# Routing arithmetic in slots instead of tiles, and a block end without GpSimd's drain, in a fused attention and two-mixture kernel

## Chip, cores and metric

The program runs on one core of a Trainium2 chip. The metric is the device time of one execution in microseconds (us); less is better.

## What is computed

Chunked attention over 2304 tokens of width 512, then two mixtures of eight experts one after the other. In each, every token goes to the expert with the largest logit. The second mixture has a capacity for each expert (576), and a token beyond it gives a row of zeros.

```python
x = attention(q, k, v)                              # chunks of 64, rows (2304, 512)
# first mixture
e_idx = np.argmax(x @ w_gate, axis=1)
out[mask] = gate_w[mask] * eom[mask, e] * (np.maximum(x[mask] @ w1[e], 0) @ w2[e])
# second mixture, on the rows of the first
for i in range(N):
    e = expert_idx[i]
    if counts[e] < capacity:
        disp[e, counts[e]] = x[i]; pos[i] = counts[e]; counts[e] += 1; keep[i] = True
...
out[i] = gate_w[i] * y[expert_idx[i], pos[i]]       # kept tokens only, zeros otherwise
```

## The kernel before

The instruction stream of each engine is written out by hand, with semaphores between them; no scheduler stands in between. It has three stages.

**Attention** goes over 18 tiles of 128 tokens in a software pipeline. Beside it each tile's logits for the first mixture are computed; the last thing that VectorE (DVE) does for a tile is to copy them out (L746).

**Routing** runs once for each mixture (`m` is 0 or 1) and gives each token a slot. The slots of an expert are consecutive and begin on a multiple of 128, so that a tile of 128 slots has one expert. It is one long chain of small VectorE instructions. `link(...)` issues an instruction with an increment of `r_step` and lets VectorE wait for it, so no two of them overlap. The steps, by line:

- L776 to L785: largest logit, one-hot row of its expert, running count over the tiles.
- TensorE (PE) adds up over the 128 partitions: the rank of each token in its expert (`ranks`) and the number of tokens of each expert (`counts`).
- L794 to L798: `count`, `share`, `ntiles` (count in tiles, rounded up by adding and taking away a large constant), `ends_f` (a running sum over the experts) and `starts`.
- L799 to L805: slot of each token, one more than its number. For `m` = 1, L802 and L803 push dropped tokens 4096 tiles away.
- L806 to L808: the slot's tile (`tile_b`) and the place in it (`pos_b`).
- L815 to L819: one-hot matrices. PE multiplies them (L1121), which puts the token numbers in the order of the slots; L831 writes the list for the first gather and raises `index_ready`.
- L840 to L867: which expert each tile has, and a table that paces the weight loads. The last of it raises `routed`.

**The tiles of a mixture**: GpSimd (POOL) gathers 128 rows by an indirect DMA (L524), PE turns them (L1148), VectorE splits them into a high and a low part (`xTh` L894, `xTl` L896), PE multiplies with the expert's weights in three passes (L1153 to L1155), and POOL scatters the result (L555). Loads of the weights come on the sync engine's (SP) queue into a ring, are rounded on ScalarE (ACT) and completed by POOL (L460).

For `m` = 1 the first gather reads what the first mixture's last scatters wrote, so POOL waits for two things ahead of it:

```python
                pool.wait_ge(index_ready, m + 1)
                if m == 1:
                    pool.wait_ge(y_out[0], total * 16)
                gather_first(0)
```

**The end.** SP waits until the last scatter has landed (L427). All engine streams stand in one `nc.Block()` (L340). At its end, which the profile puts on L56, every engine drains, four of them signal a barrier, POOL waits for the four after its own drain and then releases them all.

Of the kernel before, what the change touches and what calls it, by code (L numbers as in the profile page):

```python
# [6 lines left out]
BF16 = mybir.dt.bfloat16  # L7
F32R = mybir.dt.float32r
I32 = mybir.dt.int32
ALU = mybir.AluOpType  # L10
# [3 lines left out]
P = 128  # L14
# [9 lines left out]
def build(nc, q, k, v, wg1, wog1, w1a, w2a, wg2, wg2_cols, w1b, w2b, cap, out):  # L24
# [12 lines left out]
    NH2 = NT // 2  # L37
    ROUND = 1.5 * 2 ** 23

    DC = D // P  # L40
# [15 lines left out]
    with ctx:  # L56
        def sb(name, shape, dt=F32):
            return ctx.enter_context(nc.sbuf_tensor(name, shape, dt))
# [12 lines left out]
        iota_i = sb("iota_i", [P, P], I32)  # L71
        iota_f = sb("iota_f", [P, NTAB])
        token_i = sb("token_i", [P, 2, NT], I32)
# [8 lines left out]
        cap_i = sb("cap_i", [P, 2], I32)  # L82
        cap_f = sb("cap_f", [P, 1])

# [14 lines left out]
        slot = sb("slot", [P, NT])  # L99
        whole = sb("whole", [P, NT])  # L100
        tile_b = sb("tile_b", [P, NT], BF16)
        pos_b = sb("pos_b", [P, NT], BF16)
        count = sb("count", [P, E])
        share = sb("share", [P, E])
        ntiles = sb("ntiles", [P, E])
        ends_f = sb("ends_f", [P, E])
        starts = sb("starts", [P, E])
        slot_n = sb("slot_n", [P, NTAB])
# [57 lines left out]
        own = sb("own", [P, E, NT])  # L166
        over = sb("over", [P, E, NT])
        ranks = sb("ranks", [P, E, NT])
# [170 lines left out]

        block = ctx.enter_context(nc.Block())  # L340

# [89 lines left out]
        def _(pool):  # L431
# [56 lines left out]
            for m in range(2):  # L488
# [30 lines left out]
                def gather_first(g):  # L519
                    if reached(g, 1):  # L520
                        pool.wait_ge(g_in[m], g * 16)
                        pool.wait_ge(xT_done[m], g)
                    stand_alone(pool)
                    nc.gpsimd.indirect_dma_start(xg[:, 0:src.shape[1]], None, src,  # L524
                                                 bass.IndirectOffsetOnAxis(ap=gather_at[m][:, g:g + 1], axis=0),
                                                 bounds_check=N - 1, oob_is_err=False).then_inc(g_in[m], 16)

                if m == 0:
                    for u in range(XS):
                        pool.wait_ge(x_out[u], 16 * (NT // XS))  # L530
                    pool.wait_ge(lg2_zero, 16)
                pool.wait_ge(index_ready, m + 1)
                if m == 1:
                    pool.wait_ge(y_out[0], total * 16)
                gather_first(0)
                if m == 1:
# [163 lines left out]
        def _(dve):  # L700
            dve.wait_ge(s_const, 2)
            nc.vector.tensor_copy(iota_f[:, :], iota_i[:, 0:NTAB])
            nc.vector.tensor_copy(iota_b[:, :, :], iota_i[:, :].unsqueeze(2).to_broadcast([P, P, NH2]))
# [46 lines left out]
            def link(instruction):  # L750

                steps[0] += 1
                instruction.then_inc(r_step, 1)
                dve.wait_ge(r_step, steps[0])
# [7 lines left out]
            def over_tokens(x):  # L762
                return x[:, :].unsqueeze(2).to_broadcast([P, E, NT])

            dve.wait_ge(s_tables, 1)
            for m in range(2):

                if m == 0:
                    dve.wait_ge(lg_here, NT)
                else:  # L770
                    dve.wait_ge(lg2_in, 16)
                lg = logits[:, :, 0:E]
                if m == 1:
# [18 lines left out]
                counts = ps_rank[:, E * NT:E * NT + E]  # L792
                most = float(N) if m == 0 else cap_f[:, 0:1]
                link(nc.vector.tensor_scalar(count[:, :], counts, most, 1.0, ALU.min, ALU.max))  # L794
                link(nc.vector.tensor_scalar(share[:, :], count[:, :], (P - 1) / 2, 1.0 / P, ALU.add, ALU.mult))
                link(nc.vector.tensor_scalar(ntiles[:, :], share[:, :], ROUND, -ROUND, ALU.add, ALU.add))
                link(nc.vector.tensor_tensor_scan(ends_f[:, :], ones[:, 0:E], ntiles[:, :], 0.0, ALU.mult, ALU.add))
                link(nc.vector.tensor_tensor(starts[:, :], ends_f[:, :], ntiles[:, :], ALU.subtract))  # L798
                link(nc.vector.scalar_tensor_tensor(out=chosen[:, :, :], in0=over_tokens(starts), scalar=float(P),  # L799
                                                    in1=ranks, op0=ALU.mult, op1=ALU.add))  # L800
                if m == 1:
                    link(nc.vector.tensor_scalar(over[:, :, :], ranks, cap_f[:, 0:1], float(SKIP * P), ALU.is_ge, ALU.mult))  # L802
                    link(nc.vector.tensor_tensor(chosen[:, :, :], chosen[:, :, :], over[:, :, :], ALU.add))  # L803
                link(nc.vector.tensor_tensor(chosen[:, :, :], chosen[:, :, :], onehot[:, :, :], ALU.mult))
                link(nc.vector.tensor_reduce(slot[:, :], te(chosen[:, :, :]), AX.X, ALU.add))  # L805
                link(nc.vector.tensor_scalar(whole[:, :], slot[:, :], 1.0 / P, -63.75 / P, ALU.mult, ALU.add))  # L806
                link(nc.vector.tensor_scalar(tile_b[:, :], whole[:, :], ROUND, -ROUND, ALU.add, ALU.add))
                link(nc.vector.scalar_tensor_tensor(out=pos_b[:, :], in0=tile_b[:, :], scalar=-float(P),  # L808
                                                    in1=slot[:, :], op0=ALU.mult, op1=ALU.add))

                def tokens(x, k, n):
                    return x[:, k * NH2:(k + 1) * NH2].unsqueeze(1).to_broadcast([P, n, NH2])

                for k in range(2):
                    link(nc.vector.tensor_tensor(in_tile[:, k], iota_b[:, 0:NTAB, :], tokens(tile_b, k, NTAB), ALU.is_equal))  # L815
                    link(nc.vector.tensor_tensor(
                        at_tile[:, k], in_tile[:, k].unsqueeze(1).to_broadcast([P, NV, NTAB, NH2]),
                        values[:, :, k * NH2:(k + 1) * NH2].unsqueeze(2).to_broadcast([P, NV, NTAB, NH2]), ALU.mult))
                    nc.vector.tensor_tensor(at_pos[:, k], iota_b[:, :, :], tokens(pos_b, k, P), ALU.is_equal).then_inc(at_ready, 1)  # L819

                dve.wait_ge(gsum_ready, m + 1)
                nc.vector.reciprocal(gate[:, :], gsum[:, :]).then_inc(gate_whole, 1)
                link(nc.vector.tensor_copy(ends[m][:, 0:E], ends_f[:, :]))
                link(nc.vector.tensor_scalar_add(ends[m][:, E:E + 1], ends_f[:, E - 1:E], -float(E)))
                link(nc.vector.tensor_tensor(table_f[:, :, :], iota_f[:, :].unsqueeze(2).to_broadcast([P, NTAB, E]),
                                             ends_f[:, :].unsqueeze(1).to_broadcast([P, NTAB, E]), ALU.is_ge))

# [34 lines left out]
                if m == 0:  # L862
                    dve.wait_ge(s_w, 48)
                    link(nc.vector.tensor_copy(cap_f[:, :], cap_i[:, 0:1]))
                link(nc.vector.tensor_scalar(padding[:, :], slot_n[:, :], 0.0, float(SKIP), ALU.is_equal, ALU.mult))
# [413 lines left out]
```

## Time and profile before

| what | us |
|---|---|
| median of 3 runs | 676.22 |
| lowest and highest | 675.75 and 681.22 |
| profiled execution, its own time | 675.84 |
| span of that execution, first to last instruction | 674.1 |

The profiled execution's time is 1.7 us more than its span; that lies outside of the program's own instructions. Durations below are from this execution, which is 0.4 us faster than the median.

### The profile page before, as it was taken

Reading aid. Unit: us, or ns where it says so; the run is one execution under the profiler, and the core shown is the slowest. Engines: PE = TensorE matmul, PEld = TensorE weight load, DVE = VectorE, ACT = ScalarE, POOL = GpSimd, SP = SyncE. Lnnn points to the kernel's source line nnn. Section 1 sums busy time; section 2 is a strip of 40 time slices with the busy share of each in tenths; the row PEclk is TensorE's granted clock in tenths of the full one; section 3 lists DMA queues with packets and bytes.
Section 4 is the critical chain, followed back from the end, with each engine's and each line's share of the span. In section 5 each row is a group of like instructions: output and inputs, shape, how many; then the busy total and the mean of one; then the engine's idle time right before and its main releaser. Section 6 shows DMA issues by size and latency. Waiting matters only on the chain.

```text
span 674.1 us, 14880 instructions
## 1 busy us (share of the span) xinstructions
PE 603.4 (90%) x4126; PEld 490.6 (73%) x4127; DVE 440.2 (65%) x1014; ACT 186.0 (28%) x241; POOL 403.9 (60%) x274
## 2 busy tenths in 40 slices
PE   4888855999999999999999479999999999999593
PEld 3677734788888888888887357888888888888382
DVE  3988856478979998978989645444443545443331
ACT  2677942112330222323332200022024200233220
POOL 1112672675796749789968613573477671669961
PEclk9999985999999999999999559999999999999797
DMA  9999973496565325575654511542454451346610
GB/s 212 249 251 282 286 236 109 142 352 229 161 234 179 127 102 198 167 226 195 207 197 149 153 33 36 168 152 62 153 159 148 174 166 37 124 154 210 220 53 34
DMA packets 81997, 113.33 MB, mean 168 GB/s; under 512 B 30553, under 2 KB 48985, under 8 KB 81840
## 3 DMA queue, kind: packets, MB, share of 16 engines
q1 hardware_dynamic: 67616, 86.00, 41.7%
q0 software_dynamic: 7840, 24.64, 10.6%
q10 hardware_dynamic: 6512, 2.30, 1.3%
q8 instruction: 19, 0.31, 0.2%
q14 instruction: 10, 0.08, 0.0%
HBM read 94.05 MB, written 20.08 MB: 169 GB/s over the span
## 4 chain that ended last, share of the span: by engine, by line
PE 74%; DVE 11%; issue 5%; DMA 3%; ACT 2%; POOL 2%; POOLq 1%; ACTq 0%; DVEq 0%; SPq 0%
PE b L1153 21%; PE b L1155 20%; PE b L1154 20%; PE b L1175 5%; PE b L1069 3%; PE b L1148 2%; POOL wl L460 2%; DVE kT L730 2%; DVE qT L728 2%; DMA out<-y,sidx 1%; PE b L1057 1%; DVE xrow L741 1%; DMA qin<-in_q 1%; ACT wh L662 1%; DMA xg<-x,gather_at 1%
## 5 line engine op out<-in xcount | busy, mean ns | idle before, releaser
L460 POOL TENSOR_TENSOR wl<-ring,wh (+1 forms) x128 | 302.5, 2394 | 35.3 <-ACT wh L662 26.8
L662 ACT CAST wh<-ring 128x1024 f32 (+1 forms) x112 | 113.1, 1048 | 395.1 <-PE b L1155 296.8
L1153 PE MATMUL b<-wh,xTh 128*128 x320 | 131.8, 412 | 5.8 <-DVE xTl L896 4.0
L1153 PE MATMUL b<-wh,hTh 128*128 x320 | 130.8, 409 | 1.2 <-DVE hTl L911 1.2
L1155 PE MATMUL b<-wl,xTh 128*128 x320 | 128.3, 401 | 0.0
L1154 PE MATMUL b<-wh,xTl 128*128 x320 | 128.1, 400 | 0.0
L1154 PE MATMUL b<-wh,hTl 128*128 x320 | 127.3, 398 | 0.0
L1155 PE MATMUL b<-wl,hTh 128*128 x320 | 127.3, 398 | 0.0
L965 DVE SCALAR_TENSOR_TENSOR unread<-b,gates,wg_rows 128x512 f32<-128x512 f32 x144 | 99.3, 744 | 0.0
L881 DVE TENSOR_SCALAR h<-b 128x512 f32<-128x512 f32 x80 | 55.4, 696 | 57.5 <-PE b L1155 56.2
L920 DVE TENSOR_SCALAR sidx<-b 128x1 int32 (+1 forms) x38 | 6.2, 164 | 114.0 <-PE b L1155 60.2
L1153 PEld LDWEIGHTS b<-wh,xTh 128*128 128x128 f32 x320 | 61.3, 192 | 20.2 <-issue 7.0
L1155 PEld LDWEIGHTS b<-wl,xTh 128*128 128x128 f32 x320 | 61.0, 191 | 14.9
L1155 PEld LDWEIGHTS b<-wl,hTh 128*128 128x128 f32 x320 | 60.6, 189 | 15.1
L1153 PEld LDWEIGHTS b<-wh,hTh 128*128 128x128 f32 x320 | 60.7, 190 | 14.8 <-issue 1.6
L1154 PEld LDWEIGHTS b<-wh,xTl 128*128 128x128 f32 x320 | 61.4, 192 | 13.0
L547 POOL DMA_INDIRECT xg<-x,gidx x34 | 34.8, 1022 | 59.8 <-DVE gidx L886 52.6
L1154 PEld LDWEIGHTS b<-wh,hTl 128*128 128x128 f32 x320 | 60.8, 190 | 13.2
L905 DVE CAST hTh<-b 128x512 fp32r<-128x512 f32 x80 | 51.5, 683 | 10.4 <-PE b L1175 8.4
L911 DVE TENSOR_TENSOR hTl<-b,hTh 128x512 fp32r<-128x512 f32 x80 | 51.3, 681 | 0.1
L464 POOL DMA_DIRECT2D x<-xrow x18 | 10.1, 561 | 60.7 <-DVE xrow L741 60.7
L555 POOL DMA_INDIRECT out<-y,sidx x20 | 20.2, 1008 | 39.9 <-DVE y L924 38.1
(170 smaller groups left out, 640.6 us busy)
## 6 DMA issues: line engine op xcount, KB each, us to landing
ring<-in_moe_w SPq DMA_DIRECT2D x128, 512.0 KB, 3.5
vin<-in_v SPq DMA_DIRECT2D x72, 64.0 KB, 4.1
x<-xrow POOLq DMA_DIRECT2D x18, 256.0 KB, 4.8
out<-zeros SPq DMA_DIRECT2D x18, 256.0 KB, 3.4
qin<-in_q SPq DMA_DIRECT2D x6, 512.0 KB, 5.8
kin<-in_k SPq DMA_DIRECT2D x6, 512.0 KB, 5.8
wg_rows<-in_moe_w_gate ACTq DMA_DIRECT2D x1, 2048.0 KB, 7.4
qin<-in_q SPq DMA_DIRECT2D x2, 384.0 KB, 4.4
```

The source lines that it names most:

```text
L460: nc.gpsimd.tensor_tensor(low, src, high.bitcast(F32), ALU.subtract).then_inc(wl_here, 1)
L547: nc.gpsimd.indirect_dma_start(xg[:, 0:src.shape[1]], None, src, bass.IndirectOffsetOnAxis(ap=gidx[:, 0:1], axis=0), bounds_check=N - 1, o ...
L662: nc.scalar.copy(dst, ring[:, i % RING]).then_inc(wh_here, 1)
L881: nc.vector.tensor_scalar_max(h[:, cols], ps_h[:, cols], 0.0).then_inc((h0_here, h1_here)[half][m], 1)
L905: nc.vector.tensor_copy(hTh[:, chunks, :], ps_hT[:, half * BANK:(half + 1) * BANK].rearrange("p (c t) -> p c t", t=P)).then_inc((hTh0_here ...
L911: nc.vector.tensor_tensor(hTl[:, chunks, :], ps_hT[:, half * BANK:(half + 1) * BANK].rearrange("p (c t) -> p c t", t=P), hTh[:, chunks, :] ...
L965: nc.vector.scalar_tensor_tensor(out=unread[:, e % 2], in0=result_bank(dve, j), scalar=at(gates[m], j), in1=wg2_rows[:, e, :], op0=ALU.mul ...
L1069: last = nc.tensor.transpose(b01[:, e * BANK + g * P:e * BANK + (g + 1) * P], src[:, n // 2 % QS, g, e].rearrange("p w d -> p (w d)"), ide ...
L1153: nc.tensor.matmul(dst, high, weights(wh, *wt), start=start, stop=False)
L1154: nc.tensor.matmul(dst, low, weights(wh, *wt), start=False, stop=False)
L1155: return nc.tensor.matmul(dst, high, weights(wl, *wt), start=False, stop=stop)
L1175: last = nc.tensor.transpose(ps_hT[:, c * P:(c + 1) * P], h[:, c * P:(c + 1) * P], ident[:, :])
```

## The change

Three things are changed.

**Routing.** Sizes are kept in slots instead of tiles. Adding the constant 128 x 1.5 x 2^23 rounds a number to a multiple of 128, so one instruction (`full`) gives the rounded size of an expert with the constant still in it, and the running sum takes the constant off again (`slots_to`, shifted by one place, so that it holds starts and ends). That replaces `share`, `ntiles` and `starts`. The tile of a slot comes from one such rounding, without `whole`. For `m` = 1 one instruction makes a mask of the kept tokens (`order`) in place of L802 and L803; a dropped token gets slot 0 and so tile zero, while real tiles are numbered from one in the new table `tile_no`. `tile_no` is made once, ahead of the routing of `m` = 0. Two small memsets stand at the program's start, and one more instruction (a lower bound on the capacity) at the end of the first routing.

**POOL's waits** ahead of the first gather of `m` = 1 have changed places.

```diff
-        block = ctx.enter_context(nc.Block())
+        block = ctx.enter_context(nc.Block(no_gpsimd_drain=True))
...
-                pool.wait_ge(index_ready, m + 1)
                 if m == 1:
                     pool.wait_ge(y_out[0], total * 16)
+                pool.wait_ge(index_ready, m + 1)
                 gather_first(0)
...
-            nc.vector.tensor_copy(iota_f[:, :], iota_i[:, 0:NTAB])
+            nc.vector.tensor_scalar_mul(slots_f[:, :], iota_i[:, 0:NTAB], float(P))
+            nc.vector.memset(to_tiles[:, :], TO_TILES)
+            nc.vector.memset(slots_to[:, 0:1], 0.0)
...
                 if m == 0:
+                    link(nc.vector.tensor_scalar(tile_no[:, :, :], iota_i[:, 0:NTAB].unsqueeze(2).to_broadcast([P, NTAB, NH2]),
+                                                 float(P), float(P), ALU.mult, ALU.add))
                     dve.wait_ge(lg_here, NT)
...
-                most = float(N) if m == 0 else cap_f[:, 0:1]
-                link(nc.vector.tensor_scalar(count[:, :], counts, most, 1.0, ALU.min, ALU.max))
-                link(nc.vector.tensor_scalar(share[:, :], count[:, :], (P - 1) / 2, 1.0 / P, ALU.add, ALU.mult))
-                link(nc.vector.tensor_scalar(ntiles[:, :], share[:, :], ROUND, -ROUND, ALU.add, ALU.add))
-                link(nc.vector.tensor_tensor_scan(ends_f[:, :], ones[:, 0:E], ntiles[:, :], 0.0, ALU.mult, ALU.add))
-                link(nc.vector.tensor_tensor(starts[:, :], ends_f[:, :], ntiles[:, :], ALU.subtract))
-                link(nc.vector.scalar_tensor_tensor(out=chosen[:, :, :], in0=over_tokens(starts), scalar=float(P),
-                                                    in1=ranks, op0=ALU.mult, op1=ALU.add))
+                most = float(N) if m == 0 else cap_f[:, 1:2]
+                link(nc.vector.tensor_scalar(count[:, :], counts, 1.0, most, ALU.max, ALU.min))
+                link(nc.vector.tensor_scalar(full[:, :], count[:, :], (P - 1) / 2, TO_TILES, ALU.add, ALU.add))
+                link(nc.vector.tensor_tensor_scan(slots_to[:, 1:E + 1], full[:, :], to_tiles[:, :], 0.0, ALU.add, ALU.subtract))
+                link(nc.vector.scalar_tensor_tensor(out=chosen[:, :, :], in0=over_tokens(slots_to[:, 0:E]), scalar=P - 63.75,
+                                                    in1=ranks, op0=ALU.add, op1=ALU.add))
+                kept = onehot
                 if m == 1:
-                    link(nc.vector.tensor_scalar(over[:, :, :], ranks, cap_f[:, 0:1], float(SKIP * P), ALU.is_ge, ALU.mult))
-                    link(nc.vector.tensor_tensor(chosen[:, :, :], chosen[:, :, :], over[:, :, :], ALU.add))
-                link(nc.vector.tensor_tensor(chosen[:, :, :], chosen[:, :, :], onehot[:, :, :], ALU.mult))
+                    kept = order
+                    link(nc.vector.scalar_tensor_tensor(out=order[:, :, :], in0=ranks, scalar=cap_f[:, 0:1],
+                                                        in1=onehot[:, :, :], op0=ALU.is_lt, op1=ALU.mult))
+                link(nc.vector.tensor_tensor(chosen[:, :, :], chosen[:, :, :], kept[:, :, :], ALU.mult))
                 link(nc.vector.tensor_reduce(slot[:, :], te(chosen[:, :, :]), AX.X, ALU.add))
-                link(nc.vector.tensor_scalar(whole[:, :], slot[:, :], 1.0 / P, -63.75 / P, ALU.mult, ALU.add))
-                link(nc.vector.tensor_scalar(tile_b[:, :], whole[:, :], ROUND, -ROUND, ALU.add, ALU.add))
-                link(nc.vector.scalar_tensor_tensor(out=pos_b[:, :], in0=tile_b[:, :], scalar=-float(P),
-                                                    in1=slot[:, :], op0=ALU.mult, op1=ALU.add))
+                link(nc.vector.tensor_scalar(tile_b[:, :], slot[:, :], TO_TILES, -TO_TILES, ALU.add, ALU.add))
+                link(nc.vector.scalar_tensor_tensor(out=pos_b[:, :], in0=slot[:, :], scalar=63.75,
+                                                    in1=tile_b[:, :], op0=ALU.add, op1=ALU.subtract))
...
-                link(nc.vector.tensor_copy(ends[m][:, 0:E], ends_f[:, :]))
-                link(nc.vector.tensor_scalar_add(ends[m][:, E:E + 1], ends_f[:, E - 1:E], -float(E)))
+                link(nc.vector.tensor_scalar_mul(ends[m][:, 0:E], slots_to[:, 1:E + 1], 1.0 / P))
+                link(nc.vector.tensor_scalar(ends[m][:, E:E + 1], slots_to[:, E:E + 1], 1.0 / P, -float(E), ALU.mult, ALU.add))
...
                 if m == 0:
                     dve.wait_ge(s_w, 48)
-                    link(nc.vector.tensor_copy(cap_f[:, :], cap_i[:, 0:1]))
+                    link(nc.vector.tensor_copy(cap_f[:, 0:1], cap_i[:, 0:1]))
+                    link(nc.vector.tensor_scalar_max(cap_f[:, 1:2], cap_f[:, 0:1], 1.0))
```

VectorE, routing of the second mixture, from the counts to the slot's tile and place, before (a name left of the arrow is what is written):

```order
L794 TENSOR_SCALAR count<-b,cap_f 128x8
L795 TENSOR_SCALAR share<-count 128x8
L796 TENSOR_SCALAR ntiles<-share 128x8
L797 SCALAR_TENSOR_TENSOR ends_f<-ones,ntiles 128x8
L798 TENSOR_TENSOR starts<-ends_f,ntiles 128x8
L799 SCALAR_TENSOR_TENSOR chosen<-starts,b 128x144
L802 TENSOR_SCALAR over<-b,cap_f 128x144
L803 TENSOR_TENSOR chosen<-chosen,over 128x144
L804 TENSOR_TENSOR chosen<-chosen,onehot 128x144
L805 TENSOR_REDUCE slot<-chosen 128x18
L806 TENSOR_SCALAR whole<-slot 128x18
L807 TENSOR_SCALAR tile_b<-whole 128x18
```

The same place of VectorE's stream after the change:

```order
L797 TENSOR_SCALAR count<-b,cap_f 128x8
L798 TENSOR_SCALAR full<-count 128x8
L799 SCALAR_TENSOR_TENSOR slots_to<-full,to_tiles 128x8
L800 SCALAR_TENSOR_TENSOR chosen<-slots_to,b 128x144
L805 SCALAR_TENSOR_TENSOR order<-b,cap_f,onehot 128x144
L807 TENSOR_TENSOR chosen<-chosen,order 128x144
L808 TENSOR_REDUCE slot<-chosen 128x18
L809 TENSOR_SCALAR tile_b<-slot 128x18
```

Twelve rows have become eight; three of the four that are gone work on 8 or 18 columns, one on 144. In the first mixture the same three small ones go, and the 144-column mask isn't there in either kernel.

POOL, ahead of the first gather of the second mixture, with the semaphores that each row waits for, before:

```order
L517 TENSOR_TENSOR part<-rest,part 128x18 [waits g_step]
L534 ISA [waits index_ready]
L524 DMA xg<-x,gather_at 128x520 [waits y_out0]
```

And after:

```order
L516 TENSOR_TENSOR part<-rest,part 128x18 [waits g_step]
L532 ISA
L523 DMA xg<-x,gather_at 128x520 [waits y_out0,index_ready]
```

The row between the two is the register work for the wait on `y_out0`; it stood behind the wait for `index_ready` and now stands ahead of it.

## Rows read from the trace of the kernel before

**Rows 1.** Page: the span, and the chain that ended last, by engine.

```profile
span 674.1 us, 14880 instructions
...
PE 74%; DVE 11%; issue 5%; DMA 3%; ACT 2%; POOL 2%; POOLq 1%; ACTq 0%; DVEq 0%; SPq 0%
```

**Rows 2.** Stretches: length, busy us by engine, granted clock (PEclk), DMA share, GB/s.

```profile
115.40:119.50 4.10, 4.03 (x10) 3.20 (x11) 0.00 (x0) 0.00 (x0) 0.00 (x0) 0.50 0.97 406
...
397.10:402.80 5.70, 5.63 (x13) 4.46 (x14) 0.11 (x1) 0.00 (x0) 0.23 (x1) 0.50 0.19 50
402.80:631.50 228.70, 223.00 (x1068) 181.47 (x1066) 103.71 (x189) 43.02 (x43) 139.84 (x79) 1.00 0.42 137
631.50:641.70 10.20, 7.13 (x18) 5.49 (x19) 5.85 (x11) 1.04 (x1) 8.96 (x5) 0.50 0.62 214
```

**Rows 3.** Line L56, the block's end: duration ns, first and last start us.

```profile
L56 POOLq EVENT_SEMAPHORE  x2: 17/17/17, 674.0 to 674.0; - x2
...
L56 POOLq DRAIN  x1: 9287/9287/9287, 664.6 to 664.6; - x1
L56 SPq DRAIN  x1: 13/13/13, 667.7 to 667.7; - x1
```

**Rows 4.** Line L301: the end of SP's wait for the last scatter, same columns.

```profile
L301 SPq EVENT_SEMAPHORE  x1: 17/17/17, 667.6 to 667.6; - x1
```

**Rows 5.** Timeline of DVE, first routing: start us, us, instruction.

```profile
96.78 0.17 DVE L746 COPY logits<-b 128x16 f32<-128x16 f32 x1 [1.89 <-PE b L1105]
97.06 0.30 DVE L776 TENSOR_REDUCE lmax<-logits 128x18 f32<-128x144 f32 x1
...
100.03 0.17 DVE L795 TENSOR_SCALAR share<-count 128x8 f32<-128x8 f32 x1
100.24 0.17 DVE L796 TENSOR_SCALAR ntiles<-share 128x8 f32<-128x8 f32 x1
...
100.65 0.19 DVE L798 TENSOR_TENSOR starts<-ends_f,ntiles 128x8 f32<-128x8 f32 x1
100.88 0.30 DVE L799 SCALAR_TENSOR_TENSOR chosen<-starts,b 128x144 f32<-128x144 f32 x1
...
102.07 0.18 DVE L806 TENSOR_SCALAR whole<-slot 128x18 f32<-128x18 f32 x1
102.28 0.18 DVE L807 TENSOR_SCALAR tile_b<-whole 128x18 bf16<-128x18 f32 x1
```

**Rows 6.** Timeline of DVE, program start.

```profile
3.29 0.18 DVE L702 CAST iota_f<-iota_i 128x28 f32<-128x28 int32 x1 [3.29 <-POOL restart L447]
3.38 0.75 DVE L703 CAST iota_b<-iota_i 128x1152 bf16<-128x1152 int32 x1
```

**Rows 7.** Timeline of DVE and PE, end of the first routing.

```profile
112.09 0.15 DVE L864 CAST cap_f<-cap_i 128x1 f32<-128x1 int32 x1
...
112.17 1.12 PE L1148 MATMUL b<-ident,xg 128*128 128x128 f32 x4 [0.92 <-DMA xg<-x,gather_at]
...
113.72 0.69 DVE L894 CAST xTh<-b 128x512 fp32r<-128x512 f32 x1 [0.81 <-PE b L1148]
```

**Rows 8.** Timeline of DVE, second routing, the capacity.

```profile
382.60 0.37 DVE L802 TENSOR_SCALAR over<-b,cap_f 128x144 f32<-128x144 f32 x1
383.01 0.31 DVE L803 TENSOR_TENSOR chosen<-chosen,over 128x144 f32<-128x144 f32 x1
383.35 0.31 DVE L804 TENSOR_TENSOR chosen<-chosen,onehot 128x144 f32<-128x144 f32 x1
```

**Rows 9.** Chain that ended last, second routing: start us, us, what.

```profile
389.79 0.05 POOLq L534
...
389.88 0.02 POOLq L301
...
390.77 3.40 DMA xg<-x,gather_at
...
395.44 0.70 DVE xTh L894
```

More of the change, by code:

```diff
@@ L38, in build @@
     ROUND = 1.5 * 2 ** 23
+    TO_TILES = float(P) * ROUND
     DC = D // P
@@ L71, in build @@
         iota_i = sb("iota_i", [P, P], I32)
-        iota_f = sb("iota_f", [P, NTAB])
+        slots_f = sb("slots_f", [P, NTAB])
         token_i = sb("token_i", [P, 2, NT], I32)
@@ L82, in build @@
         cap_i = sb("cap_i", [P, 2], I32)
-        cap_f = sb("cap_f", [P, 1])
+        cap_f = sb("cap_f", [P, 2])
         smax = sb("smax", [P, 2, G])
@@ L99, in build @@
         slot = sb("slot", [P, NT])
-        whole = sb("whole", [P, NT])
         tile_b = sb("tile_b", [P, NT], BF16)
@@ L103, in build @@
         count = sb("count", [P, E])
[L104 to L107, printed above, removed]
+        full = sb("full", [P, E])
+        to_tiles = sb("to_tiles", [P, E])
+        slots_to = sb("slots_to", [P, E + 1])
         slot_n = sb("slot_n", [P, NTAB])
@@ L166, in build @@
         own = sb("own", [P, E, NT])
-        over = sb("over", [P, E, NT])
+        tile_no = sb("tile_no", [P, NTAB, NH2], BF16)
         ranks = sb("ranks", [P, E, NT])
@@ L762, in over_tokens @@
             def over_tokens(x):
-                return x[:, :].unsqueeze(2).to_broadcast([P, E, NT])
+                return x.unsqueeze(2).to_broadcast([P, E, NT])
             dve.wait_ge(s_tables, 1)
@@ L814, in _ @@
                 for k in range(2):
-                    link(nc.vector.tensor_tensor(in_tile[:, k], iota_b[:, 0:NTAB, :], tokens(tile_b, k, NTAB), ALU.is_equal))
+                    link(nc.vector.tensor_tensor(in_tile[:, k], tile_no[:, :, :], tokens(tile_b, k, NTAB), ALU.is_equal))
                     link(nc.vector.tensor_tensor(
@@ L822, in _ @@
                 nc.vector.reciprocal(gate[:, :], gsum[:, :]).then_inc(gate_whole, 1)
-                link(nc.vector.tensor_copy(ends[m][:, 0:E], ends_f[:, :]))
-                link(nc.vector.tensor_scalar_add(ends[m][:, E:E + 1], ends_f[:, E - 1:E], -float(E)))
-                link(nc.vector.tensor_tensor(table_f[:, :, :], iota_f[:, :].unsqueeze(2).to_broadcast([P, NTAB, E]),
-                                             ends_f[:, :].unsqueeze(1).to_broadcast([P, NTAB, E]), ALU.is_ge))
+                link(nc.vector.tensor_scalar_mul(ends[m][:, 0:E], slots_to[:, 1:E + 1], 1.0 / P))
+                link(nc.vector.tensor_scalar(ends[m][:, E:E + 1], slots_to[:, E:E + 1], 1.0 / P, -float(E), ALU.mult, ALU.add))
+                link(nc.vector.tensor_tensor(table_f[:, :, :], slots_f[:, :].unsqueeze(2).to_broadcast([P, NTAB, E]),
+                                             slots_to[:, 1:E + 1].unsqueeze(1).to_broadcast([P, NTAB, E]), ALU.is_ge))
                 dve.wait_ge(slot_done, m + 1)
```

## Prediction, made before the changed kernel had run

> **What bounds the kernel now.** I read the page first: of the chain that ended last, 74% is TensorE and 11% VectorE [rows 1]. Between the two routings and after them TensorE is fed almost without a gap (223.0 us busy of 228.7) [rows 2], so the edits of the routing can't make a mixture shorter; they can only let it begin earlier. What begins earlier ends earlier there, because the weight loads, the casts and the scatters all wait for TensorE or for each other and move along with it. The places to look at are therefore three: the two routings, in which TensorE waits for VectorE, and the end, in which everything waits for one engine.
>
> The end comes first, since it is the largest. In the rows of the block's end [rows 3] the reader is to see that GpSimd's drain runs from 664.6 for 9.3 us, to 673.9, while SP, which has seen the last scatter land at 667.6 [rows 4], drained at 667.7. For the last 6.2 us before 673.9 nothing in the program is going on but this drain. GpSimd's two barrier instructions come at 674.0, right behind it, and the span ends at 674.1 [rows 1].
>
> Then the timeline of VectorE in the routings, read from start to start, since each instruction there waits for the one before: a small one (8 or 18 columns) lasts 0.17 to 0.19 us and the next starts 0.20 to 0.23 us after it [rows 5].
>
> **The block's end.** With the drain gone, the last to arrive at the barrier is SP, at 667.7. It now signals by an instruction of its own, where the drain did it; I take 0.1 us for it, since GpSimd's two barrier instructions, both at 674.0, are less than that apart [rows 3], and 0.2 us from there to the end of the span, as before from 673.9 to 674.1. The program's end comes at 668.0, **6.1 us earlier**. GpSimd itself has issued its scatter long before. The drains of the other four engines stay; none of them ends later than SP's.
>
> Nothing in the trace shows what this drain does in its 9.3 us, so its price outside of the block is open. From the one side, all of the 6.1 us are saved. From the other, the work is done by somebody else after the program's last instruction, and the saving is nothing, or less than nothing (rivals, below). I take the first: the scatter's landing, the only thing that the output needs, is waited for by SP and is over at 667.6.
>
> **First routing.** Three small steps go: `share` to `ntiles` 0.21, `starts` to `chosen` 0.23, `whole` to `tile_b` 0.21, together 0.65 us [rows 5]. Two come in. `tile_no` stands behind the last copy of the logits and ahead of the largest logit on VectorE, and no work covers it: the stream is in order, and VectorE has nothing else there. It reads 252 elements of 32-bit integers spread out as `iota_b` is made; between the casts of 28 elements (0.18) and 1152 elements (0.75) that gives 0.29 us [rows 6]. `lmax` started 0.28 us after the logits' copy [rows 5]; with `tile_no` starting at that copy's end (0.17) and ending 0.29 later, plus 0.03 for the link, it starts 0.49 after: 0.21 us later. Bounds: 0.17 if it starts while the copy is still ending, 0.37 if it goes at the pace of the 144-column instructions (0.30, [rows 5]), which would be about 0.42 for 252. The second is the bound on the capacity: `cap_f` lasts 0.15 and takes a step of 0.2 us [rows 7], so 0.20 more at the end of the chain. It stands behind `index_ready`, so the gather doesn't see it, but `routed` does, and the split of the first rows (`xTh`) waits for both. In the first routing it was VectorE that came last: TensorE had turned the rows at 113.3 (112.17 + 1.12), and `xTh` began at 113.72 [rows 7]. So the sum there is VectorE's: 0.65 - 0.21 - 0.20 = **0.24 us** earlier, between 0.08 and 0.28. The two memsets at the start are free: VectorE is through with its tables before the first loads are turned, and they are two of the kind that takes less than the cast of 0.18 [rows 6]; without that cover they would cost some 0.2.
>
> **Second routing.** The same three steps, 0.65 us, and of the capacity's two steps (0.41 and 0.34, [rows 8]) one remains. The new mask reads the ranks and `cap_f` as L802 did, so I give it L802's step, 0.41; 0.34 are saved, or 0.41 if it takes the step of the plain 144-column instruction behind it. `tile_no` and `cap_f` aren't made again. The changed order of GpSimd's waits takes the register work (389.79 to 389.88, [rows 9]) off the way from `index_ready` to the gather: 0.09. Behind the wait for `y_out`, which now stands first, GpSimd has only this gather, which needs both; that wait was over at once when it came second (0.02 at 389.88, [rows 9]), so nothing new is held up. Behind `index_ready` come the gather (3.40), the turning and `xTh` at 395.44 [rows 9], all moved alike; the rest of VectorE's chain is shorter by the same 0.99. Sum 0.65 + 0.34 + 0.09 = **1.08 us**, between 0.9 and 1.15.
>
> **The sum.** 6.1 + 0.24 + 1.08 = 7.4. From the profiled execution's own time, 675.84 - 7.4 = **668.4**. That execution was 0.4 us faster than the median of the runs shown (676.22), and the forecast is made against its own time, so against that median the gain is 7.8.
>
> **The granted clock** spreads this. TensorE waits at half clock (0.50, 1.2 GHz) through both routings and keeps it for 4.1 us of full work behind the first and 5.7 behind the second [rows 2]; each us there does half of a us's work. If it rises at the same moment as now although the second mixture begins 1.3 us earlier, half of that, 0.65, is lost: 669.1. If it rises 4.1 us after the beginning there too, another 0.8 is won: 667.6. A third such stretch, 10.2 us with TensorE busy for 7.1 near the end [rows 2], can shift in the same way, by some 0.5 either way. That puts the forecast's own range at 666.8 to 669.6.
>
> **The rivals.** *The drain only moves.* Somebody after the program waits for what the drain waited for, and the end stays where it was but for the routing: 675.84 - 1.3 = 674.5. For it: the drain lasts 6.2 us beyond the landing of the scatter that it follows [rows 3, 4], so something goes on there, and the time of an execution is 1.7 us longer than its span, so something behind the program is counted. Against it: those 1.7 us leave little room for 6. The Trainium skill, in "Runtime: NRT & Kernel Launch", section on the preamble and postamble, has a barrier that waits for all engines (some 1.5 us) and resets behind every kernel, and "VectorE: DVE Perf Modes", section "The DRAIN you can't avoid", has drains of about 12 ns on all five engines there. By the first, if its barrier also met GpSimd's unfinished work, the sum would be 674.5; by the second those drains are too short to matter and it stays 668.4. No row here shows that stretch.
>
> *The drain is a fixed price, paid later.* It began at 664.6, beside the last scatter. If its 9.3 us are work of its own, and are done in series behind the barrier's release (668.0 - 1.3 = 666.7), the execution ends at 666.7 + 9.3 + 1.7 = 677.7: slower than before by 1.9. It decides as soon as more than 7.4 us of drain are left behind the barrier. Against it speaks that it takes both, a fixed price and somebody who pays it inside of the counted time.
>
> *The routing gives nothing*, because the start of the mixtures hangs on something beside VectorE (the weights' pieces, the clock): 675.84 - 6.1 = 669.7. For it: in the first routing the gain is a difference of three small terms. Against it: every step of the chain from `lmax` to the gather is VectorE's or TensorE's and follows the one before at once [rows 5, 9].
>
> **How the numbers follow.** Forecast 0.76, the drain only moves 0.13, routing gives nothing 0.07, fixed price paid later 0.04. The range 666.8 to 670.2 takes in the forecast with its clock and the routing without a gain, 0.83 less the tails, so about 8 in 10; the two cases of the moved drain are left out. About 1% (6.8 us) is what a measurement of this kernel can tell from no change. The forecast's 7.4 is close to it: within its range I give three in four to more than 1%, that is 0.57 in all. Slower by over 1% would need 683, beyond every case: 0.02. The rest, 0.41, is within 1%.
>
> **What would show it.** In the profile after: no drain of GpSimd at the block's end, SP's drain as the last before the barrier, and 0.3 us from it to the span's end; span near 666.7. Time less span is 1.7 again; if it is nearer to 8, the drain has moved. From `lmax` to the first gather's list 0.65 us less in the first routing and about 1.0 less in the second, `tile_no` at 0.29 us between logits and `lmax`, the mask at 0.37. The first product of the second mixture starts some 1.3 us earlier. The prediction is wrong if the time outside of the span grows, or if the clock's rise takes back or adds more than a us.

## The result, and the profile after

The changed kernel takes 669.53 us in the median of 6 runs (668.71 to 672.06), the kernel before beside it 676.24 (675.75 to 681.22). The ratio, taken over the runs and not from these two medians, is 0.9895, with a 95% interval of 0.9872 to 0.9918. The profiled execution took 668.71 with a span of 667.0, so the time outside of the span is 1.7 us as before. The forecast was 668.4.

The block's end, from the view of one line (duration in ns, first and last start in us), answers to [rows 3]:

```profile
L57 SPq EVENT_SEMAPHORE  x2: 17/17/17, 666.8 to 667.0; - x2
L57 POOLq EVENT_SEMAPHORE  x2: 17/17/17, 666.8 to 666.9; - x2
L57 ACTq DRAIN  x1: 3427/3427/3427, 644.1 to 644.1; - x1
L57 PEldq DRAIN  x1: 3077/3077/3077, 658.9 to 658.9; - x1
L57 DVEq DRAIN  x1: 780/780/780, 662.3 to 662.3; - x1
L57 SPq DRAIN  x1: 13/13/13, 666.7 to 666.7; - x1
```

GpSimd has no drain any more; these four are all that are left. SP sees the last scatter land at 666.7 (at 667.6 before, [rows 4]), and the program is over 0.3 us later. Before, it went on for 6.5 us. This difference, 6.2 us, is most of the 7.1 us by which the span is shorter.

The first routing on the timeline of VectorE (start us, us, instruction), against [rows 5, 7]:

```profile
96.84 0.17 DVE L747 COPY logits<-b 128x16 f32<-128x16 f32 x1 [1.68 <-PE b L1108]
96.94 0.28 DVE L770 TENSOR_SCALAR tile_no<-iota_i 128x252 bf16<-128x252 int32 x1
97.25 0.30 DVE L779 TENSOR_REDUCE lmax<-logits 128x18 f32<-128x144 f32 x1
...
107.15 0.18 DVE L833 TENSOR_SCALAR gather_at<-slot_n 128x28 int32<-128x28 f32 x1
...
111.95 0.15 DVE L867 TENSOR_SCALAR cap_f<-cap_f 128x1 f32<-128x1 f32 x1
...
113.58 0.69 DVE L897 CAST xTh<-b 128x512 fp32r<-128x512 f32 x1 [0.81 <-PE b L1151]
```

`tile_no` took 0.28 us, but began 0.10 after the copy and not at its end, so `lmax` starts 0.41 after the copy in place of 0.28. From the copy to `xTh` it is now 16.73 us, before 16.94.

The second routing, same view, against [rows 8]:

```profile
377.78 0.30 DVE L779 TENSOR_REDUCE lmax<-logits 128x18 f32<-128x144 f32 x1
...
379.33 0.31 DVE L786 TENSOR_TENSOR onehot<-order,least 128x144 bf16<-128x144 f32 x1
379.67 0.57 DVE L788 TENSOR_TENSOR_SCAN upto<-restart,onehot 128x144 bf16<-128x144 f32 x1
...
381.66 0.37 DVE L805 SCALAR_TENSOR_TENSOR order<-b,cap_f,onehot 128x144 f32<-128x144 f32 x1
382.06 0.31 DVE L807 TENSOR_TENSOR chosen<-chosen,order 128x144 f32<-128x144 f32 x1
...
388.09 0.18 DVE L833 TENSOR_SCALAR gather_at<-slot_n 128x28 int32<-128x28 f32 x1
...
393.89 0.69 DVE L897 CAST xTh<-b 128x512 fp32r<-128x512 f32 x1 [0.56 <-PE b L1151]
```

Three of the rows of the kernel before:

```profile
377.91 0.30 DVE L776 TENSOR_REDUCE lmax<-logits 128x18 f32<-128x144 f32 x1
...
379.45 0.50 DVE L783 TENSOR_TENSOR onehot<-order,least 128x144 bf16<-128x144 f32 x1
...
379.99 0.79 DVE L785 TENSOR_TENSOR_SCAN upto<-restart,onehot 128x144 bf16<-128x144 f32 x1
```

The new mask has L802's duration (0.37) and step (0.40). From `lmax` to `xTh` it is 16.1 us, before 17.5 (377.91 to 395.44). That is 1.4 us less, and more than the edits hold: the one-hot rows took 0.50 us before and 0.31 now, the running count 0.79 and 0.57, and neither of the two instructions was changed. Two executions are not enough to tell that apart; the table behind the experiments has thirteen.

The chain that ended last, same place, against [rows 9]:

```profile
393.14 0.20 DVE b L870
393.34 0.14 DVEq L304
...
393.52 0.19 DVEq L304
...
393.89 0.70 DVE xTh L897
```

In this execution VectorE's own chain is what ends last, where it was the gather and the turning before. It is last by less than 0.1 us (the turning ends at 393.7), and in the seven other profiles of the new routing the chain goes through the turning again; the part on the prediction comes back to this.

The stretches at half clock behind the first products (length, busy us, granted clock), against [rows 2]:

```profile
115.30:118.50 3.20, 3.17 (x8) 2.51 (x9) 0.00 (x0) 0.00 (x0) 0.00 (x0) 0.50 0.98 411
395.60:401.80 6.20, 6.17 (x15) 4.82 (x16) 0.65 (x1) 0.00 (x0) 0.11 (x1) 0.50 0.17 46
```

3.2 and 6.2 us in place of 4.1 and 5.7, so about 0.4 us less work is lost to half clock in the first and 0.3 more in the second.

### The profile page after: what moved, and what is told of

The parts are those of the page before. It is cut to its first block, busy times and chain, and to the rows that moved or that the text cites. A ratio compares the mean times of both kernels' runs of the same rounds, so it can differ in the third digit from the quotient of the medians.

```text
span 667.0 us, 14880 instructions
## 1 busy us (share of the span) xinstructions
PE 603.5 (90%) x4126; PEld 491.1 (74%) x4127; DVE 438.8 (66%) x1011; ACT 186.2 (28%) x241; POOL 404.7 (61%) x274
## 4 chain that ended last, share of the span: by engine, by line
PE 75%; DVE 11%; issue 5%; DMA 4%; ACT 2%; POOL 2%; POOLq 0%; ACTq 0%; DVEq 0%; SPq 0%
PE b L1156 21%; PE b L1157 21%; PE b L1158 20%; PE b L1178 5%; PE b L1072 3%; PE b L1151 2%; POOL wl L459 2%; DVE kT L731 2%; DMA out<-y,sidx 1%; DMA ring<-in_moe_w 1%; DVE qT L729 1%; PE b L1060 1%; DVE xrow L742 1%; ACT wh L661 1%; DMA qin<-in_q 1%
```

## The experiments

**The two halves.** One kernel has the block's end alone, the other the routing and the order of GpSimd's waits alone; the changed kernel ran beside them.

```diff
 e1, on the kernel before
-        block = ctx.enter_context(nc.Block())
+        block = ctx.enter_context(nc.Block(no_gpsimd_drain=True))
 e2, on the changed kernel
-        block = ctx.enter_context(nc.Block(no_gpsimd_drain=True))
+        block = ctx.enter_context(nc.Block())
```

> The kernel before with the block's end alone changed. Theory (the drain's time after the last scatter's landing was all exposed, and nobody pays it later): span 6.2 us shorter than before, ratio 0.991, time less span still 1.7 us. Rival (the drain moves behind the program): span 6.2 shorter, but time less span near 8 and ratio 1.000.

Measured: ratio 0.9901 (0.9874 to 0.9927), 670.5 against 676.67 us; time less span 1.7 us in each of the five runs. The theory holds: the drain is not paid later in the time that is counted. In its profile SP's drain is at 669.8 and the span ends at 670.1:

```profile
L56 POOLq EVENT_SEMAPHORE  x2: 17/17/17, 669.9 to 670.0; - x2
L56 SPq DRAIN  x1: 13/13/13, 669.8 to 669.8; - x1
```

> The changed kernel with GpSimd's drain put back. Theory (the routing's edits make the mixtures begin earlier by some 0.2 and 1.0 us, and the granted clock hands back up to half of that): ratio 0.998 to 0.999, that is 0.6 to 1.3 us. Rival (the 1.5 us by which the second mixture began earlier in the changed kernel's profile are all the change's): 1.5 us, 0.9978. From `lmax` to `xTh` in the second routing: theory 16.1 to 16.6 us, depending on what GpSimd does beside the one-hot rows; rival 16.1 again. The drain lasts 9.3 us again.

Measured: ratio 0.9989 (0.9974 to 1.0004), 13 runs, 676.56 against 676.67 us. The size that the theory gives is inside of the interval, and so is no gain; 1.5 us (0.9978) is inside too. In its profile the drain takes 9.3 us again, and the second routing 16.4 us from `lmax` to `xTh`, with the one-hot rows at 0.62. This execution lasted 681.04 us: the attention was over only at 102.92 (96.78 before, [rows 5]):

```profile
102.92 0.17 DVE L747 COPY logits<-b 128x16 f32<-128x16 f32 x1 [2.12 <-PE b L1108]
...
384.06 0.30 DVE L779 TENSOR_REDUCE lmax<-logits 128x18 f32<-128x144 f32 x1
...
400.43 0.69 DVE L897 CAST xTh<-b 128x512 fp32r<-128x512 f32 x1 [0.66 <-PE b L1151]
```

> The changed kernel as it is, beside the two halves on the same chip. Both theories: ratio 0.988 to 0.991. If the halves add up, its gain is that of the drain alone plus that of the routing alone, within 0.5 us; if its executions spread more than those before (668.7 to 672.1 against 675.8 to 678.2), the spread should also show here.

Measured: ratio 0.991 (0.9885 to 0.9935), 670.68 us (669.29 to 671.87). The halves' gains are 6.2 and 0.1 us in the medians, the whole's 6.0. They add up within the 0.5 us, but the routing's part can't be seen in times: the changed kernel is no faster here than the one with the block's end alone. The spread is not the change's either; the 17 runs of the kernel before beside it went from 674.94 to 679.66.

**What the drain is.** In this kernel GpSimd waits for the last landing before the block's end:

```diff
 e4, on the kernel before
                 else:
                     scatter(total - 1)
+                    pool.wait_ge(y_out[1], total * 16)
```

> The kernel before, with GpSimd waiting for the last scatter's landing ahead of the block's end, so that its drain begins some 3 us later. Theory A (the drain waits for something that ends 6.3 us after the landing): the drain takes 6.3 us and the span stays 674. Theory B (the drain is a fixed piece of work of some 8 to 9 us once the last descriptors are made): it takes 8 to 9.3 us, and the span is 2 to 3 us longer, 676 to 677. Theory C (it only waits for landings): under 0.2 us, span 668.

```profile
L56 SPq DRAIN  x1: 13/13/13, 667.4 to 667.4; - x1
L56 POOLq DRAIN  x1: 8083/8083/8083, 667.5 to 667.5; - x1
```

Theory B: 8.1 us, with everything landed and SP drained when it begins. In the kernel before, too, it lasted 8.1 us from the moment at which the last scatter's descriptors were made (664.85 + 0.97 = 665.8) to 673.9; the first 1.2 of its 9.3 us were that issue:

```profile
664.85 0.97 POOL L555 DMA_INDIRECT out<-y,sidx  x1 [3.51 <-DVE y L924]
```

So the drain does not wait for the scatter; it has work of its own. The span's end comes 13.7 us behind the last of L1153's matmuls, where it was 11.8: 1.9 us longer, a little under the 2 to 3 expected, since the drain starts 1.9 us after this execution's last descriptors (665.6 to 667.5).

Then two drains in a row:

```diff
 e5, on the kernel before
                 else:
                     scatter(total - 1)
+                    pool.drain()
```

> The kernel before with one more drain of GpSimd ahead of the block's own. Theory (a drain is a fixed piece of work of 8.1 us, whatever was done before): the first takes 9.3 us with the last descriptors in it, the second 8.1; from TensorE's last matmul to the end of the span 11.8 + 8.1 = 19.9 us. Rival (a drain settles once what the DMAs left): the second takes under 0.2 us as at the program's start, and the end stays at 11.8.

```profile
L597 POOLq DRAIN  x1: 9287/9287/9287, 669.8 to 669.8; - x1
...
L56 POOLq DRAIN  x1: 41/41/41, 679.1 to 679.1; - x1
```

The rival is right: the second takes 0.04 us, and the end stays at 11.9 us (like the 11.8 of the expectation, counted from the last of L1153's matmuls). So the 8.1 us are not a price of every drain: the first one settles what is left over from the DMAs before it, and for the second nothing is left. The next two ask what this work depends on.

```diff
 e8, on the changed kernel, behind the attention;  e10, on the kernel before, with m == 1
+                if m == 0:
+                    pool.drain()
                 top = lmax[:, :].unsqueeze(2).to_broadcast([P, NT, E])
                 pool.wait_ge(top_ready, m + 1)
```

> The changed kernel with a drain of GpSimd behind the attention, where it has issued 18 plain DMAs and no indirect one. Theory (fixed work of 8.1 us as soon as GpSimd issues DMAs at all): 8.1 us there. Rival (the price grows with what was issued or comes from the indirect ones): 2 us or less. Either way it delays GpSimd's part of the gates, so the time of the whole is not compared.

```profile
L493 POOLq DRAIN  x1: 4966/4966/4966, 95.3 to 95.3; - x1
...
95.38 2.34 POOL L459 TENSOR_TENSOR wl<-ring,wh 128x1024 fp32r<-128x1024 f32 x1 [0.17 <-ACT wh L611]
100.39 0.43 POOL L496 TENSOR_TENSOR lshift<-logits,lmax 128x144 f32<-128x144 f32 x1 [2.67 <-issue]
```

Of the drain's 5.0 us the first 2.4 lie beside the subtraction issued ahead of it, which ends at 97.7; 2.6 us stay, behind 18 plain DMAs. The fixed 8.1 falls; 2.6 is over the rival's 2 as well. The packets of the last of these DMAs end at about 99.0, inside of the 2.6 us, so a wait for them is not excluded here.

> The kernel before with one more drain of GpSimd between the mixtures, behind 58 of its 98 DMAs. Theory A (the price grows with the DMAs since the last drain; 2.6 us behind 18 and 8.1 behind 98 make 1.35 us and 0.069 a DMA): 5.3 us behind GpSimd's last work there and 4.1 at the end, so the span's end comes 7.8 us behind TensorE's last matmul in place of 11.8. Theory B (it grows with all DMAs so far, drained or not): 5.3 there and 8.1 at the end. Theory C (8.1 as soon as indirect DMAs were issued since the last one): 8.1 both times. The added drain delays GpSimd's part of the second routing, so the time of the whole is not compared.

```profile
L494 POOLq DRAIN  x1: 9842/9842/9842, 376.8 to 376.8; - x1
...
L56 POOLq DRAIN  x1: 4633/4633/4633, 666.1 to 666.1; - x1
...
380.82 0.99 POOL L579 DMA_INDIRECT x<-h,late_idx  x1 [0.30 <-issue]
...
666.36 0.97 POOL L557 DMA_INDIRECT out<-y,sidx  x1 [3.51 <-DVE y L926]
```

Counted from the end of the last issue, the drain between the mixtures lasts 4.8 us (381.8 to 386.6) and the one at the end 3.4 (667.3 to 670.8); the span ends 7.1 us behind the last of L1153's matmuls. That is theory A, a little below its numbers: the two share out what one did before, 8.3 against 8.1 us. Per DMA it is 0.083 (4.8 for 58), 0.086 (3.4 for 40) and 0.083 (8.1 for 98). Only the 18 plain ones alone cost more, 0.14 each, and a price by kind doesn't explain that: the 58 are those 18 and 40 indirect ones, and if 40 indirect ones cost 3.4 as at the end, 1.4 are left for the 18 and not 2.6. What the work counts, DMAs, packets or bytes, isn't separated here either; every DMA of GpSimd has 80 packets and 0.25 MB in the mean.

**The tables early.** Made at the start and in a wait of VectorE, `tile_no` and the capacity's bound should cost nothing.

```diff
 e6 and e9, on the changed kernel
+            nc.vector.tensor_scalar(tile_no[:, :, :], iota_i[:, 0:NTAB]..., float(P), float(P), ALU.mult, ALU.add)
             nc.vector.memset(to_tiles[:, :], TO_TILES)
...
+                if m == 0:
+                    dve.wait_ge(s_w, 48)
+                    link(nc.vector.tensor_copy(cap_f[:, 0:1], cap_i[:, 0:1]))
+                    link(nc.vector.tensor_scalar_max(cap_f[:, 1:2], cap_f[:, 0:1], 1.0))
                 dve.wait_ge(slot_done, m + 1)
```

The same instructions are taken away from where they stood in the changed kernel (L770, L866 and L867).

> The changed kernel with `tile_no` made at the program's start and the capacity's two numbers made while VectorE waits for the slots. Theory (both stand uncovered in the first routing): from the last copy of the logits to `xTh` 16.4 us in place of 16.72, of that 0.13 ahead of `lmax` and 0.19 behind the gather's list. Rival (the gather or the turning of the rows comes last as soon as VectorE is shorter): 16.6. Second routing unchanged at 16.1 to 16.4.

```profile
97.19 0.17 DVE L749 COPY logits<-b 128x16 f32<-128x16 f32 x1 [1.67 <-PE b L1108]
97.46 0.30 DVE L779 TENSOR_REDUCE lmax<-logits 128x18 f32<-128x144 f32 x1
...
113.41 0.69 DVE L897 CAST xTh<-b 128x512 fp32r<-128x512 f32 x1 [0.80 <-PE b L1151]
```

16.2 us from the copy to `xTh`, in place of 16.7: 0.5 us, of that 0.13 ahead of `lmax` as expected, and more than expected behind the gather's list, since both capacity instructions left that place. This one execution took 666.48 us, so the same kernel was timed, beside the changed one.

> The kernel of the early tables once more, timed. Theory (0.5 us of the first routing are saved and nothing else): ratio to before 0.0007 below that of the changed kernel on the same chip, less than the executions' spread can tell. Rival (its one look, 664.8 us of span, was more than luck): 2 us below the changed kernel, 0.997 of it.

> The changed kernel beside the early tables on the same chip. Both theories: ratio 0.989 to 0.992.

Measured: early tables 0.9909 (0.988 to 0.9937), 670.43 us; changed kernel 0.9906 (0.9879 to 0.9933), 670.27 us. The routing is 0.5 us shorter in each of its two profiles, and these times can't show it; the 666.48 lies below all six of them (669.32 to 671.78) and was luck, as the theory had it.

**The clock.** Matmuls that compute nothing used fill TensorE's gaps in the routing: 4 ahead of the one-hot rows, 8 behind the ranks, 2 behind the slots, 1 behind the gates and 4 behind the first turning, for each mixture.

```diff
 e7, on the changed kernel
+            def warm(n):
+                for _ in range(n):
+                    nc.tensor.matmul(b01[:, 0:56 * NH2], below[:, :], iota_b[:, 0:56, :].rearrange("p a b -> p (a b)"),
+                                     start=True, stop=True)
...
+                warm(4)
                 pe.wait_ge(onehot_ready, m + 1)
```

> The changed kernel with 19 more matmuls for each routing on TensorE (bf16, 504 columns, into a PSUM bank that nobody reads then), in the gaps in which TensorE waits for VectorE and for the gather. They compute nothing that is used. Theory (the half clock behind the routings costs half of 3 to 6 us each, and the clock follows what the engine does in the routing): the first products begin at full clock or reach it sooner, 2 to 6 us less in all, ratio to before 0.982 to 0.987. Rival (the clock rises no sooner, and the added matmuls stand in the way of the real ones): equal to the changed kernel or up to 2 us slower, ratio 0.991 to 0.994.

```profile
95.00:116.40 21.40, 16.91 (x78) 8.75 (x77) 15.26 (x55) 5.17 (x8) 9.09 (x18) 0.52 0.27 95
116.40:119.90 3.50, 3.48 (x8) 2.81 (x9) 0.00 (x0) 0.00 (x0) 0.00 (x0) 0.50 1.04 440
...
397.10:399.80 2.70, 2.66 (x6) 2.15 (x7) 0.00 (x0) 0.00 (x0) 0.21 (x1) 0.50 0.35 99
```

Measured: ratio 0.9911 (0.989 to 0.9931), 670.23 us. TensorE is busy for 16.9 of the 21.4 us ahead of the first product, and the clock still rises only 3.5 and 2.7 us behind the first products; in the twelve other profiles it is 2.8 to 6.2. The added matmuls were in nobody's way and won nothing that the times show: both routings are as long as without them (below), and from the second `xTh` to the first product it is 1.73 us, as in e3, although the chain that ended last goes through four of them there. What would make the clock rise inside of the routing stays open.

**Thirteen executions side by side**, worked out from their traces, in us: when the last copy of the logits starts; from there to the first `xTh`; from the second `lmax` to the second `xTh`; from the second mixture's first product to the last of L1153's matmuls; from that one's end to the span's end.

| kernel | attention | first routing | second routing | second mixture | end |
|---|---|---|---|---|---|
| before | 96.8 | 16.94 | 17.53 | 265.2 | 11.8 |
| e1, end alone | 99.8 | 16.94 | 17.27 | 264.0 | 5.6 |
| e4, GpSimd waits | 98.1 | 16.96 | 17.35 | 263.6 | 13.7 |
| e5, two drains | 101.0 | 16.93 | 17.22 | 264.4 | 11.9 |
| e10, drain between | 99.1 | 16.92 | 17.22 | 264.4 | 7.1 |
| changed | 96.8 | 16.73 | 16.12 | 265.8 | 5.6 |
| changed, e3 | 99.2 | 16.72 | 16.30 | 263.8 | 5.6 |
| changed, e11 | 98.3 | 16.71 | 16.05 | 263.7 | 5.6 |
| e2, routing alone | 102.9 | 16.72 | 16.37 | 265.4 | 11.8 |
| e7, added matmuls | 97.9 | 16.74 | 16.36 | 262.9 | 5.6 |
| e8, drain in the middle | 98.2 | 16.85 | 16.29 | 263.9 | 5.6 |
| e6, tables early | 97.2 | 16.22 | 16.15 | 263.7 | 5.6 |
| e9, tables early | 99.7 | 16.21 | 16.19 | 264.8 | 5.6 |

The three columns that the change touches vary by about 0.3 us at most within a kind of kernel. The two that it doesn't touch vary by 6 and by 3 us. The first mixture, from its first product to the second `lmax`, isn't in the table: it takes 262.4 to 263.1 us in all but e5, where it takes 264.5.

## Why the prediction was right

**The block's end** was put at 6.1 us and is 6.2 (11.8 less 5.6), the same in every pair of executions. The bound on the other side, that somebody else pays, is refuted for the time that is counted: time less span is 1.65 to 1.78 us in every run of every kernel with and without the drain that was timed. (In e4, e5 and e10, one execution each, it is 2.0 to 2.1 us; why is open, and all three have the drain at the end.) The rival of the fixed price was right in its first half: the drain is work of its own, not a wait for the landing, as e4 shows. Its second half, that the work is done in series behind the barrier, did not happen inside of the counted time, and neither did the other rival, that somebody behind the program waits for it. Whether it is done later, or not at all, no trace here shows. The Trainium skill, "VectorE: DVE Perf Modes", section "The DRAIN you can't avoid", has short drains (about 12 ns) on all engines behind a kernel; the 1.7 us that stayed as they were agree with that, and no run here shows those drains themselves.

**The first routing** was put at 0.24 and is 0.22 (16.94 to 16.72). Its terms came out otherwise, and the sum is right by luck. 0.65 for the three steps holds; `tile_no` delays `lmax` by 0.13 and not by 0.21, since it starts before the copy has ended, and so lies below the bound given (0.17); the capacity's bound has its 0.19. These alone would give 0.33. The missing 0.11 is in an instruction that nobody changed, the multiplication by the one-hot rows:

```profile
101.21 0.39 DVE L804 TENSOR_TENSOR chosen<-chosen,onehot 128x144 f32<-128x144 f32 x1
```

```profile
100.98 0.50 DVE L807 TENSOR_TENSOR chosen<-chosen,onehot 128x144 f32<-128x144 f32 x1
```

The first row is of the kernel before, the second of the changed one. It takes 0.32 to 0.39 us in the five executions with the old routing and 0.49 to 0.50 in the eight with the new one; why wasn't tried. The prediction had no term for it, so from `lmax` to the gather's list it is 0.52 us less in the pair of profiles and not 0.65. Its upper bound for `tile_no`, 0.37, would by its own numbers be 0.34 (0.17 + 0.42 + 0.03 - 0.28); nothing hangs on that.

**The second routing** was put at 1.08. The one pair of profiles shows 1.41. Over the table, the five kernels with the old routing have 17.32 in the mean and the eight with the new one 16.23: 1.09. The rest of the pair's 1.41 is the one-hot row and the running count, which take 0.31 to 0.63 and 0.46 to 0.79 us in one and the same code. In the kernel before the longer ones stood beside an indirect DMA and a subtraction of GpSimd, and that neighbourhood moves with GpSimd's weight pieces; in e5 and e10, where neither stands beside them, both are at their shortest (0.31 and 0.46). That it is the cause was not tried. The step on GpSimd's waits was right in its size: from the gather's list to the gather's issue it is 1.19 to 1.20 us with the old order and 1.08 to 1.09 with the new one. How much of it arrives hangs on VectorE's own chain, which ends at almost the same time; the prediction took it to be 0.99 us shorter and did not ask which of the two would then come last. In the changed kernel's own profile VectorE's chain is last, by less than 0.1 us; in the seven others with the new order the chain goes through the turning, as here in e3 (chain that ended last), though VectorE is through less than 0.1 us ahead of it:

```profile
395.52 1.13 PE b L1151 x4
...
396.68 0.02 DVEq L894
```

From the list to `xTh` it is 5.91 us in the mean before and 5.86 after, so half of the 0.1 us arrives. The other 1.04 of the 1.09 lie ahead of the list, where the prediction had 0.99.

**The sum**, 7.4, is what the columns give on average (6.2 + 0.22 + 1.09 = 7.5), and the profiled execution agrees (668.71 for 668.4). That it agrees so closely is in part luck: the two executions that are compared have the two shortest attentions of the thirteen, 0.1 us apart, and the second routing's extra 0.3 us is set off by a second mixture 0.6 us longer. The times of many runs show 6.0 to 6.9 us, and of the routing's 1.3 us they show between nothing and 0.7; in the two later timings the changed kernel's medians, 670.7 and 670.3, lie just above the range that was given (666.8 to 670.2), beside 676.7 and 677.2 for the kernel before. The mean second mixture is the same with the old and the new routing (264.3 and 264.2), so nothing shows that the clock takes the gain back; in the traces the gain is there, and in the times it lies under the spread.

**The spread** is the step that was mis-sized. The prediction gave it to the granted clock behind the two routings and near the end, within a us or so. The clock does that (half clock for 2.7 to 6.2 us behind a first product), but the larger part is the attention, which the change doesn't touch and which ends between 96.8 and 102.9. There, too, the difference is in TensorE's own time: the same 1620 matmuls keep it busy for 74.0 to 74.9 us in the five executions whose attention ends by 98.1, and for 75.8 to 79.7 in the eight others, while it idles for 21.9 to 23.8 us in no such order. So, as far as these traces go, the prediction named what spreads the times and left out the stage in which it does so most (lines at the end). The low end of its range, 666.8, is also not what its terms give (667.6 - 0.5 = 667.1). With an attention that varies so much, three in four was too much for a gain of over 1%, given the mechanism: the three timings gave 1.05, 0.90 and 0.94%, each with more than 0.2% either way.

## What to carry to other kernels

Look at what the last engine does behind the last landing: a drain of GpSimd stands in the profile as a row of the sequencer and not as busy time, and with many DMAs issued by GpSimd it can be the end of the program. If another engine already waits for the output's landing, it need not be in the end's way.

Small instructions taken out of a serial chain are worth their start-to-start distance as long as the others keep their length (here an unchanged one became 0.1 us longer), and a trace shows that to 0.05 us; a time does not, where a stage next to it varies by 6 us. Judge such edits by the same chain in several traces, from a fixed first to a fixed last instruction, and ask at its end which of the chains that meet there is now the later one, in more than one trace too: here the changed kernel's first profile showed another one than the seven that followed.

## What the runs showed of the hardware that wasn't expected

- In this kernel a drain of GpSimd took 8.1 us behind 98 DMAs that GpSimd had issued since the last one, 4.8 behind 58 and 3.4 behind 40 (0.083 to 0.086 each), counted from the moment at which the last one's descriptors were made. Begun after the landing it still took 8.1, and with nothing new 0.04. Behind 18 plain DMAs it took 2.6, more than that rate gives.
- TensorE's granted clock did not rise in the routing though added matmuls kept the engine busy for 16.9 of 21.4 us.
- The attention's length differs by up to 6 us between executions of the same code. The 16 DMA engines don't tell the short ones from the long ones: the view gives them a share of 0.96 to 1.07, which is all of the time, in each of the thirteen. VectorE, ScalarE and GpSimd are each busy as long in all of them, within 0.5 us. TensorE is not. The whole attention of the kernel before and of e2, three us near its start, and a stretch at half clock in e2:

```profile
0.00:96.80 96.80, 74.38 (x1620) 61.83 (x1621) 70.82 (x150) 64.17 (x118) 31.49 (x50) 0.99 1.00 258
22.00:25.00 3.00, 2.97 (x79) 2.43 (x78) 2.85 (x6) 2.46 (x5) 0.77 (x1) 1.00 1.02 266
```

```profile
0.00:102.90 102.90, 79.67 (x1620) 65.94 (x1621) 71.05 (x151) 64.25 (x118) 31.46 (x50) 0.97 0.98 243
22.00:25.00 3.00, 3.00 (x41) 2.88 (x42) 2.35 (x5) 0.81 (x2) 0.77 (x1) 1.00 0.84 228
90.60:94.00 3.40, 3.31 (x66) 2.28 (x58) 1.63 (x4) 2.59 (x5) 2.76 (x2) 0.50 1.08 287
```

